# Token tiles of 512 in place of 384 in a retention layer with two gated layers behind it

### What does this kernel compute?

```python
# q, k, v: 4 batches, 8 heads, 768 positions, 64 wide
for t in range(S):
    state = gamma * state + outer(k[t], v[t])
    y[t] = scale * q[t] @ state
x = y as [3072 tokens, 512]
h = x @ w_in                                  # 512 -> 2048
g = where(h >= 1, h, where(h <= -1, 0, (h + 1) ** 2 / 4))
x = g @ w_out                                 # 2048 -> 512
a, b = x @ w1, x @ w2                         # 512 -> 1024
out = ((a * b) @ w3) @ w_out2                 # 1024 -> 1024 -> 512
```

### Which lines change?

A tile is four attention chunks (512 tokens), so there are six tiles in place of eight, in both layers. All matmuls that had 384 columns have 512; those of layer 2's down product keep their size, with four accumulator banks in use in place of three. The places of the attention stages between the steps are set anew, in the fold as well, where four chunks now run and five are loaded; the output tile is emptied in four parts into two buffers, and the engine programs have no loops. The diff below is cut: the renaming of (i, t) to T and the dropped loops look the same in all engines.

```diff
-CHUNKS = 3
+CHUNKS = 4
 TILE = CHUNKS * CHUNK
...
-ATTN_AT = stages_at(0, 2, 4, 5, 7, 9, 10, 12, 14)
-ATTN_AFTER_HALF = stages_at(-1, 3, 5, 5, 8, 10, 10, 13, 14)
-
-CHUNK_IN_ROW = {1: (0, 1), 3: (0, 2), 6: (1, 0)}
+ATTN_AT = stages_at(0, 2, 4, 4, 6, 8, 8, 10, 11, 11, 13, 15)
+ATTN_AFTER_HALF = stages_at(-1, 2, 4, 4, 6, 8, 8, 10, 11, 11, 13, 14)
+
+CHUNK_IN_ROW = {1: 1, 3: 2, 5: 3, 6: 4}
+
+CHUNK_IN_FIRST_TILE = {1: 5, 5: 6, 9: 7}
...
-        x1_sb = attn_work[:, 1536:3072].rearrange("p (k t) -> p k t", k=KD)
+        x1_sb = attn_work[:, KD * TILE:2 * KD * TILE].rearrange("p (k t) -> p k t", k=KD)
...
-        fold_sb = [gate[:, :, :].rearrange("p b t -> p (b t)")[:, 0:D]] * (J2 - 1)
+        fold_sb = [gate[:, 0, 0:D]] * (J2 - 1)
...
-        out_sb = qkv
+        out_sb = [qkv[:, :, :, :].rearrange("p b m n -> p (b m) n")[:, 0:CHUNKS, :], stage[:, :, :]]
...
-            layer1_tile(0, 0)
-            with pe.Fori(0, 3) as i:
-                for t in (1, 2):
-                    layer1_tile(i, t)
-            layer1_tile(0, TILES - 1, attention=False)
...
+            for T in range(TILES):
+                layer1_tile(T, attention=T < TILES - 1)
...
                 if not attention:
                     dve.wait_ge(x1_stored, 16 * T)
+                if attention:
+                    dve.wait_ge(x_split, CHUNKS * (T + 2))
                 dve.wait_ge(x1_done, 3 * T + 2)
...
-                dve.wait_ge(out_done, 2 * T + 2)
-                nc.vector.tensor_copy(out_sb[:, t % 2, 1, :], acc_ps[1][:, :]).then_inc(out_by_dve, 1)
...
+                for m in (1, 3):
+                    if m == 1:
+                        dve.wait_ge(out_done, 3 * T + 2)
+                    else:
+                        dve.wait_ge(p_used, J2 * (T + 1))
+                    nc.vector.tensor_copy(out_sb[T % 2][:, m, :], acc_ps[m][:, :]).then_inc(out_by_dve, 1)
...
-    nc = bacc.Bacc("TRN2", target_bir_lowering=False, num_devices=1)
+    nc = bacc.Bacc("TRN2", target_bir_lowering=False, num_devices=1, dynamic_dma_scratch_size=1024)
```

More of the change, by code:

```diff
@@ L248, in piece_source, with chunk_no, step_no @@
             return columns.rearrange("(k p) f -> p k f", p=P)
[L252 to L256, removed]
+        def chunk_no(T, c):
+            return CHUNKS * T + c
+        def step_no(T, j):
+            return J1 * T + j
         block = ctx.enter_context(nc.Block())
@@ L280, in load_piece, with load_chunk @@
                 sp.dma_start(dst, src).then_inc(loaded, 16)
[L282 to L286, removed]
+            def load_chunk(n):
+                parity = n % 2
+                batch, place = n // CPB, n % CPB * CHUNK
+                rows = slice(place, place + CHUNK)
+                if n >= 2:
                     sp.wait_ge(attn_done, n - 1)
-                place = (3 * t + c) % CPB * CHUNK
-                rows = slice(place, place + CHUNK)
                 for m, src in ((1, k), (2, v)):
-                    entry = window(src.rearrange("b s h d -> (b s h d)"), entry_at, D * SEQ)
-                    sp.dma_start(qkv[:, parity, m, :], entry.rearrange("(s n) -> s n", n=D)[rows, :]
+                    sp.dma_start(qkv[:, parity, m, :], src[batch].rearrange("s h d -> s (h d)")[rows, :]
                                  ).then_inc(qkv_loaded[parity], 16)
@@ L295, in load_chunk, with load_x1, store_out @@
                                  (k_t, k_raw)):
-                    if src is k_t and not (t == 0 and c == 0):
+                    if src is k_t and n > 0:
                         sp.wait_ge(qk_split, n)
-                    entry = window(src.rearrange("b h d s -> (b h d s)"), entry_at, D * SEQ)
-                    sp.dma_start(dst, entry.rearrange("(a p s) -> p a s", p=P, s=SEQ)[:, :, rows]
+                    sp.dma_start(dst, src[batch].rearrange("(a h) d s -> (h d) a s", h=2)[:, :, rows]
                                  ).then_inc(qkv_loaded[parity], 16)
[L302 to L305, removed]
+            def load_x1(T):
+                if T >= 2:
                     sp.wait_ge(x1_split, KD * (T - 1))
-                if isinstance(T, int) and T == 0:
+                if T == 0:
                     sp.wait_ge(x1_stored, 16)
[L309 to L319, removed]
+                sp.dma_start(x1_raw[:, T % 2, :, :], x1_dram[:, :, T * TILE:(T + 1) * TILE]
+                             ).then_inc(x1_loaded[T % 2], 16)
+            def store_out(T):
+                rows = out[T * TILE:(T + 1) * TILE, :].rearrange("(m p) n -> p m n", p=P)
+                for m in range(CHUNKS):
+                    sp.wait_ge((out_by_act, out_by_dve)[m % 2], 2 * T + m // 2 + 1)
+                    sp.dma_start(rows[:, m, :], out_sb[T % 2][:, m, :]).then_inc(out_stored[T % 2], 16)
             for n in range(NSTAGE + EXTRA):
@@ L337, in _ @@
                     load_piece(n)
[L338 to L342, removed]
-                for t in (1, 2):
-                    for c in range(CHUNKS):
-                        load_chunk(i, t + 1, c)
+                if j in CHUNK_IN_FIRST_TILE:
+                    load_chunk(CHUNK_IN_FIRST_TILE[j])
+            for n in range(2 * CHUNKS, TILES * CHUNKS):
+                load_chunk(n)
             sp.wait_ge(fold_stored, 16 * (J2 - 1))
@@ L353, in _, with attn_scores @@
                     sp.wait_ge(attn_done, TILES * CHUNKS)
-                    load_x1(0, 0)
+                    load_x1(0)
             sp.wait_ge(x1_stored, 16 * TILES)
[L356 to L362, removed]
+            load_x1(1)
+            for T in range(TILES):
+                if 1 <= T < TILES - 1:
+                    load_x1(T + 1)
+                store_out(T)
             for s in out_stored:
-                sp.wait_ge(s, 48 * TILES // 2)
+                sp.wait_ge(s, 16 * CHUNKS * TILES // 2)
         @block.tensor
         def _(pe):
-            def attn_scores(i, t, c):
-                pe.wait_ge(qk_split, chunk_no(i, t, c) + 1)
+            def attn_scores(T, c):
+                pe.wait_ge(qk_split, chunk_no(T, c) + 1)
                 for a in range(PAIRS):
@@ L380, in attn_scores, with attn_out @@
                 last.then_inc(scores_done, 1)
[L382 to L386, removed]
+            def attn_out(T, c):
+                n = chunk_no(T, c)
+                parity = n % 2
+                in_batch = n % CPB
                 pe.wait_ge(probs_ready, n + 1)
@@ L407, in attn_out, with up @@
                 last.then_inc(attn_done, 1)
[L409 to L414, removed]
+            attn_stage = {"split": lambda T, c: None, "scores": attn_scores, "out": attn_out}
+            def up(T, j):
+                n = step_no(T, j)
+                first = T == 0
                 if j == 0:
-                    pe.wait_ge(x_split, chunk_no(i, t, CHUNKS))
+                    pe.wait_ge(x_split, chunk_no(T, CHUNKS))
                 if first:
@@ L428, in up, with down @@
                 last.then_inc(h_done, 1)
[L430 to L434, removed]
+            def down(T, j):
+                n = step_no(T, j)
+                first = T == 0
                 if first:
@@ L466, in fold, with layer1_tile @@
                     last.then_inc(fold_done, 1)
-            def layer1_tile(i, t, attention=True):
+            def layer1_tile(T, attention=True):
                 for j in range(J1):
-                    up(i, t, j)
+                    up(T, j)
                     if j >= 2:
-                        down(i, t, j - 2)
+                        down(T, j - 2)
                     for stage_name, c in ATTN_AT.get(j, []) if attention else []:
-                        attn_stage[stage_name](i, t + 1, c)
-                down(i, t, J1 - 2)
-                down(i, t, J1 - 1)
+                        attn_stage[stage_name](T + 1, c)
+                down(T, J1 - 2)
+                down(T, J1 - 1)
             for place, (row, part) in enumerate(HALVES):
@@ L480, in _, with gate_up @@
                 for stage_name, c in ATTN_AFTER_HALF.get(place, []):
-                    attn_stage[stage_name](0, 0, c)
-            layer1_tile(0, 0)
-            with pe.Fori(0, 3) as i:
-                for t in (1, 2):
-                    layer1_tile(i, t)
-            layer1_tile(0, TILES - 1, attention=False)
-            def gate_up(i, t, j):
-                n = 16 * i + 8 * t + j
-                first = isinstance(n, int) and t == 0
+                    attn_stage[stage_name](0, c)
+            for T in range(TILES):
+                layer1_tile(T, attention=T < TILES - 1)
+            def gate_up(T, j):
+                n = J2 * T + j
+                first = T == 0
                 if j == 0:
-                    pe.wait_ge(x1_split, KD * (2 * i + t + 1))
+                    pe.wait_ge(x1_split, KD * (T + 1))
                 if first:
@@ L509, in gate_up, with down2 @@
                     last.then_inc(done, 1)
[L511 to L515, removed]
+            def down2(T, j):
+                n = J2 * T + j
```

(135 more changed lines are left out.)

63 lines of the change are left out of this document (24 added, 39 removed).

### Where does the old version spend its time?

How to read it: one execution, slowest core, us unless ns; L and a number is a source line. 1 busy time by engine, 2 the same in 40 slices (tenths; PEclk the granted TensorE clock), 3 DMA queues, 4 the chain that set the end, 5 groups by cost and what they waited for, 6 DMA issues and landing times.

```text
span 1084.8 us, 16374 instructions
## 1 busy us (share of the span) xinstructions
PE 1072.6 (99%) x6528; PEld 1028.9 (95%) x6528; DVE 514.2 (47%) x900; ACT 337.1 (31%) x633; POOL 0.2 (0%) x4
## 2 busy tenths in 40 slices
PE   7999999999999999999999999999999999999998
PEld 5899999999999999999999999999999999999997
DVE  6768755656556566475566476222222212222211
ACT  5535433333333243243333354222222222222211
POOL 0000000000000000000000000000000000000000
PEclk9999999999999999999999999999999999999999
DMA  8844321212121121211120142101101010101000
GB/s 268 250 144 147 97 69 42 64 48 60 42 69 40 39 69 42 64 50 42 59 72 17 40 147 67 59 14 46 50 10 58 0 58 0 58 0 58 1 30 30
DMA packets 75467, 68.33 MB, mean 63 GB/s; under 512 B 3600, under 2 KB 60944, under 8 KB 75408
## 3 DMA queue, kind: packets, MB, share of 16 engines
q1 hardware_dynamic: 70032, 59.07, 17.7%
q10 hardware_dynamic: 5376, 8.39, 2.1%
HBM read 52.76 MB, written 14.68 MB: 62 GB/s over the span
## 4 chain that ended last, share of the span: by engine, by line
PE 96%; DMA 2%; DVE 1%; SPq 1%; issue 0%; ACT 0%; DVEq 0%
PE h_ps L424 25%; PE acc_ps L443 25%; PE h_ps L505 12%; PE attn_ps L505 12%; PE acc_ps L532 12%; PE attn_ps L375 3%; PE attn_ps L403 2%; PE h_ps L460 2%; PE attn_ps L392 2%; PE attn_ps L399 1%; DMA stage<-in_w_t 1%; DMA attn_work<-in_k_t 1%; SPq L280 1%; DVE q_parts L731 0%; DVE k_parts L735 0%
## 5 line engine op out<-in xcount | busy, mean ns | idle before, releaser
L424 PE MATMUL h_ps<-x_parts,slots_a 128*128 128x384 f32 x1536 | 288.2, 337 | 1.7 <-issue 1.7
L443 PE MATMUL acc_ps<-g_parts,slots_b 128*128 128x384 f32 x1536 | 284.3, 334 | 0.0
L424 PEld LDWEIGHTS h_ps<-x_parts,slots_a 128*128 128x128 f32 x1536 | 265.7, 188 | 7.1 <-issue 6.0
L443 PEld LDWEIGHTS acc_ps<-g_parts,slots_b 128*128 128x128 f32 x1536 | 267.9, 188 | 0.0
L859 DVE TENSOR_TENSOR gate<-gate,attn_ps 128x384 f32<-128x384 f32 x64 | 35.4, 554 | 259.6 <-PE attn_ps L505 259.6
L505 PE MATMUL h_ps<-x_parts,slots_a 128*128 128x384 f32 x768 | 144.8, 337 | 0.0
L505 PE MATMUL attn_ps<-x_parts,slots_a 128*128 128x384 f32 x768 | 143.4, 334 | 0.0
L532 PE MATMUL acc_ps<-slots_b,g_parts 128*128 128x512 f32 x576 | 142.0, 393 | 0.0
L505 PEld LDWEIGHTS h_ps<-x_parts,slots_a 128*128 128x128 f32 x768 | 136.2, 188 | 4.8
L505 PEld LDWEIGHTS attn_ps<-x_parts,slots_a 128*128 128x128 f32 x768 | 134.0, 188 | 0.0
L602 ACT CAST g_parts<-gate 128x384 fp32r<-128x384 f32 x128 | 65.7, 514 | 206.8 <-PE acc_ps L443 117.9
(11 more groups left out here) (46 smaller groups left out, 544.6 us busy)
## 6 DMA issues: line engine op xcount, KB each, us to landing
qkv<-in_k SPq DMA_DIRECT2D x24, 256.0 KB, 2.7
qkv<-in_v SPq DMA_DIRECT2D x24, 256.0 KB, 2.9
qkv<-in_q_t SPq DMA_DIRECT2D x24, 256.0 KB, 3.7
attn_work<-in_k_t SPq DMA_DIRECT2D x24, 256.0 KB, 2.9
x_scratch<-attn_work ACTq DMA_DIRECT2D x8, 768.0 KB, 3.9
attn_work<-x_scratch SPq DMA_DIRECT2D x8, 768.0 KB, 5.1
out<-qkv SPq DMA_DIRECT2D x24, 256.0 KB, 2.1
stage<-in_w_out SPq DMA_DIRECT2D x19, 256.0 KB, 3.3
```

The lines of the kernel that those rows point to most:

```text
L424: last = nc.tensor.matmul(h_ps[j % 2][:, 0:TILE], slots_a[:, j, w, kc * P:(kc + 1) * P], x_parts[:, t % 2, x, kc, :], start=(kc == 0 and ( ...
L443: last = nc.tensor.matmul(acc_ps[m][:, 0:TILE], slots_b[:, j, w, m * P:(m + 1) * P], g_parts[:, j % 2, x, :], start=(j == 0 and (w, x) == ...
```

### How fast was the old version?

| | before |
|---|---|
| time, median of 3 (lowest, highest) | 1087.33 us (1087.21, 1087.93) |
| profiled execution, span | 1084.8 us |
| PE busy | 1072.6 us (99%), 6528 matmuls |
| PE weight loads busy | 1028.9 us (95%) |
| DVE, ACT busy | 514.2 us (47%), 337.1 us (31%) |
| PE's share of the chain that ended last | 96% |
| idle of PE before the up matmuls (L424) | 1.7 us, on issue |
| granted TensorE clock | 1.000 |

### What did the forecast say?

The prediction took TensorE as the bound, 1072.6 us busy of a 1084.8 us span. From 1087.3 us it took 10.7 (width), 1.7 (loop returns) and 1 (tile boundaries), added 4 (opening): 1077.9, say 1078.0 us, range 1072 to 1086.

### What happened to the run time?

Run time went down by 1.6%.

The kernel after takes 1069.88 us (median, 1069.56 to 1070.56) beside 1087.53 us for the kernel before on the same occasions: ratio 0.9835, 95% interval 0.982 to 0.9849, so 17.65 us faster.

The account below looks back on a forecast made before the run.

Parts of the forecast that it names:

- About 10 to 13 ns of each matmul don't depend on its width: Up, down and gate matmuls: 4608 at 173.3 ns become 3456 at 228 ns, a gain of 10.7 us.
- the way to a loss: Layer 2's nine matmuls at 231 ns each, taken to suggest that 512 columns cost four thirds of 384; slower 0.08.
- Loop returns 1.7 us and tile boundaries 1 us: Layer 1: gains of 1.7 us TensorE idled on issue at two loop returns, about 1 us from two fewer tile boundaries.
- The opening loses 4 us: Opening: first scores, moved before the fourth fold half, idle about 3 us more; the second chunk, two halves earlier, perhaps 1 us.
- No new wait on VectorE in the tiles: Steps after the opening: elementwise operations get longer, but a step grows from 4.16 to 5.5 us, so no new wait.
- The strongest rival: All widened matmuls: 512 columns cost 231 ns, so width gains nothing and a rougher opening ends at 1090 us; slower 0.08.

### Why the gain was foreseen and its size was not

**The main cause of the outcome: each matmul pays 13.3 ns that don't depend on its width, and the change takes away 1152 matmuls.** Up, down and projection matmuls fell from 4608 of 384 columns to 3456 of 512. One of 384 costs 173.3 ns (twelve in 2.08 us), one of 512 costs 226.7 ns (twelve in 2.72 us); 4608 x 173.3 - 3456 x 226.7 ns = 15.4 us of the 17.65 us. With the projections of the kernel after cut in two matmuls of 256 columns each, and nothing else changed, it took 1085.62 us in place of 1069.88 us: 1152 matmuls more with the same columns cost 15.7 us, and one of 256 took 120.0 ns, again 256/2.4 + 13.3 (1.1 us of the 15.7 are a change of width that this cut brings in).

**"About 10 to 13 ns of each matmul don't depend on its width": right in kind, too small in size.** This is the term of the sum that was mis-sized. It put a matmul of 512 columns at 228 ns, from two rows that were each read up to a neighbour of another width: twelve scores matmuls of 256 in 1.43 us, 0.01 us under their 12 x 120.0 ns, which made the line too steep, and 24 fold matmuls in 5.47 us, 0.03 us over their 24 x 226.7 ns. It cost 226.7 ns, so 10.7 us were forecast where 15.4 us came. Its own upper figure would have served better: 1152 x 13 ns are 15.0 us. The 384 column row alone would have told it: 173.3 - 384/2.4 = 13.3 ns at a granted clock of 1.00. The Trainium skill's page "TensorE: Matmul & The Clock Gate", section "Wait — 56ns, not 53.3ns?", has the same form, N/2.4 plus a fixed part, but with 2.5 ns as the fixed part; by that, the gain would be estimated at 1152 x 2.5 ns = 2.9 us. The traces here show 13.3 ns at three widths for float32 data rounded for the matmul and a weight load before each one, and the measurement decides. How much of the 13.3 ns belongs to new weights for every matmul is open, as no run kept the weights.

**A term that the sum put at nothing: the change of width in layer 2.** In the kernel before each step of layer 2 turned from 24 matmuls of 384 columns to nine of 512 and back, and took 6.267 us where the matmuls alone make 6.20. 56 such turns at 0.067 us are 3.7 us, and they are gone with all widths at 512. The nine that took 231 ns each were read in the prediction as the sign of a price per column, and so as the way to a loss; they were matmuls of 226.7 ns and the price of the turn. With the down products of the kernel before done in pairs, so that the width changes half as often with the same waits, the kernel took 1085.61 us in place of 1087.74 us. In that kernel's trace the first ten matmuls of 512 columns behind narrower ones took 231 ns each and the next eight 226.6 ns; why is open.

**Loop returns 1.7 us and tile boundaries 1 us: the sum came out, the parts did not.** With the loops written out alone, and still eight tiles, the kernel took 1084.2 us in place of 1087.74 us, and in the traces the stretch from the first up to the first projection got 2.6 us shorter. A return cost more than the 0.84 us of idle before it: the next matmul came 1.0 us later than without the loop, and the 36 up matmuls behind it took 0.2 us more. The boundaries gave next to nothing. Without the loops, the time that the first group of up matmuls of a tile took beyond its 173.3 ns each is 0.3 us over all seven boundaries.

**The opening loses 4 us: right.** The first up starts 8.1 us later, 4.0 us of it for the fourth chunk's attention and 4.1 us lost. The forecast had 3 us at the first scores and 1 us at the second. The first scores start 0.1 us sooner with 2.7 us less of matmuls before them, so 2.6 us are lost there, and 1.5 us behind them, with a wait of 1.37 us for the second split of k. With these stages one fold half later the kernel took 1070.54 us, no less than the 1069.88 us: a wait of 2.83 us came in their place, and in the profiled execution 2.8 us went to a granted clock of 0.50 behind it.

**No new wait on VectorE in the tiles: right.** PE has no idle before the up, down and projection matmuls of the kernel after.

The terms together: 15.4 + 3.7 + 2.6 us of gain, less 4.1 us in the opening, 0.6 us more from the last matmul's start to the end (4.3 us in place of 3.7, a term that the prediction left out) and 0.1 us in the rest of layer 1, make 16.9 us. The spans differ by 16.7 us, the medians by 17.65 us; the profiled execution of before was one of the quicker ones.

**The strongest rival, that 512 columns cost four thirds of 384 and the kernel ends at 1090 us, falls** with the 120.0, 173.3 and 226.7 ns of 256, 384 and 512 columns.

### What carries over to other kernels?

Where TensorE is 99% busy, look at what a matmul costs beyond its columns: take the distance of starts within a long stretch of one width, subtract columns/2.4, and multiply what is left by the number of matmuls that a wider tile would save. A row read up to a neighbour of another width holds the price of the change as well, and a few tenths of a per cent on one matmul are whole microseconds over thousands. Don't fill up with a narrow one: in these kernels twelve matmuls of 384 columns and twelve of 128 took 3.40 us where twelve of 512 took 2.72 us.

### What did the runs show of the hardware that was not expected?

- A matmul of 128 columns with its own weights took 110 ns, where one of 256 took 120.0 ns: the 128 further columns cost 10 ns, where 128 more cost 53.3 ns from 256 to 384 and from 384 to 512.
- A turn between 384 and 512 columns and back cost 0.067 us, whatever waits stood there: nine, 18 or 27 matmuls of 512 in a row all took 0.04 us over 226.7 ns each, and the rest of the loss stood in the matmuls of 384 behind them.
- A loop return in layer 1 cost 1.2 to 1.3 us, and one in layer 2 nothing: the stretch from the first projection to the last matmul took 400.28 us with the loop and without it.
- With 2.83 us of idle before the second scores, behind a stretch of full work at clock 1.00, the granted clock stood at 0.50 for more than 5 us, and 2.8 us were lost on 24 matmuls. The length of the wait alone doesn't decide it: in the profiled execution of the kernel with the projections cut in two, 2.76 us of idle before the first scores left the granted clock at 1.00, and so did the 2.09 and 1.37 us of the kernel after. Executions of the same kernel differed too: four of five with the longer wait had a mean clock of 0.996 or 0.998 (1070.3 to 1071.5 us) and one kept 1.000 (1068.52 us); of four of the kernel after, one had 0.998 (1070.56 us).
